# Turning the x blocks of a mixing stage by a VectorE block transpose and SBUF-to-SBUF transfers instead of TensorE

**Profiler page.** How to read it: one execution, slowest core, us unless ns; L and a number is a source line. 1 busy time by engine, 2 the same in 40 slices (tenths; PEclk the granted TensorE clock), 3 DMA queues, 4 the chain that set the end, 5 groups by cost and what they waited for, 6 DMA issues and landing times.

```text
span 863.0 us, 28592 instructions
## 1 busy us (share of the span) xinstructions
PE 803.3 (93%) x12288; PEld 744.7 (86%) x12288; DVE 573.1 (66%) x1068; ACT 458.8 (53%) x881; POOL 330.7 (38%) x390
## 2 busy tenths in 40 slices
PE   2588999999999998899999999999999999999998
PEld 1467788878778786689999999999999999999997
DVE  5678999999999998658256256266356646537444
ACT  6758888888888786454243242252444324234221
POOL 8868788898787853051000000000121221222120
PEclk9979999999999999999999999999999999999999
DMA  8113121111211101110000000010500100100101
GB/s 296 57 54 115 55 57 52 56 48 57 59 44 56 35 22 56 79 57 1 1 1 1 0 0 0 1 48 17 211 1 1 55 1 1 55 0 0 55 1 55
DMA packets 21668, 38.04 MB, mean 44 GB/s; under 512 B 1841, under 2 KB 15665, under 8 KB 21553
## 3 DMA queue, kind: packets, MB, share of 16 engines
q1 hardware_dynamic: 21552, 36.35, 13.0%
HBM read 31.56 MB, written 4.72 MB: 42 GB/s over the span
## 4 chain that ended last, share of the span: by engine, by line
PE 61%; DVE 21%; ACT 7%; issue 7%; POOL 2%; DMA 1%; DVEq 0%; ACTq 0%; POOLq 0%
PE dense_ps L1114 17%; PE dense_ps L1116 17%; PE dense_ps L1115 17%; DVE w_more L697 6%; DVE t L701 5%; DVE state_pair L742 3%; ACT t L481 1%; DVE state L733 1%; DVE yf L746 1%; DVE ul_pair L726 1%; ACT ul_pair L481 1%; PE extra_ps L916 1%; PE front_ps L854 1%; PE z_ps L895 1%; PE z_ps L898 1%
## 5 line engine op out<-in xcount | busy, mean ns | idle before, releaser
L1316 POOL TENSOR_TENSOR vn_f<-vn_f 128x384 f32<-128x384 f32 x24 | 24.5, 1021 | 393.6 <-ACT vn_f L1361 393.6
L1114 PE MATMUL dense_ps<-w_spatial_pair,vn_pair 128*128 128x384 f32 x336 | 112.2, 334 | 0.0
L1115 PE MATMUL dense_ps<-w_spatial_pair,vn_pair 128*128 128x384 f32 x336 | 112.2, 334 | 0.0
L1116 PE MATMUL dense_ps<-w_spatial_pair,vn_pair 128*128 128x384 f32 x336 | 112.2, 334 | 0.0
L697 DVE TENSOR_TENSOR w_more<-t_ps,ident_band_lower 64x256 f16<-64x256 f32 x192 | 79.9, 416 | 3.2 <-PE t_ps L877 0.6
L1557 DVE TENSOR_TENSOR vn_pair<-vn_f,vn_pair 128x384 fp32r<-128x384 f32 x48 | 31.5, 658 | 58.8 <-ACT vn_pair L1323 58.8
L701 DVE STREAM_TRANSPOSE t<-z 128x512 f16<-128x512 f16 x96 | 64.9, 694 | 4.9 <-ACT z L481 4.9
L1114 PEld LDWEIGHTS dense_ps<-w_spatial_pair,vn_pair 128*128 128x128 f32 x336 | 63.1, 188 | 0.0
L1115 PEld LDWEIGHTS dense_ps<-w_spatial_pair,vn_pair 128*128 128x128 f32 x336 | 63.1, 188 | 0.0
L1116 PEld LDWEIGHTS dense_ps<-w_spatial_pair,vn_pair 128*128 128x128 f32 x336 | 63.1, 188 | 0.0
L481 ACT ACTIVATE z<-z_ps 128x256 f16<-128x256 f32 x120 | 44.8, 381 | 28.5 <-PE z_ps L898 28.0
(11 more groups left out here) (229 smaller groups left out, 2567.8 us busy)
## 6 DMA issues: line engine op xcount, KB each, us to landing
qT_in<-in_q SPq DMA_DIRECT2D x24, 256.0 KB, 2.7
k_in<-in_k SPq DMA_DIRECT2D x24, 192.0 KB, 2.4
v_in<-in_v SPq DMA_DIRECT2D x24, 192.0 KB, 2.4
outT<-g_f SPq DMA_DIRECT2D x6, 576.0 KB, 3.1
w_spatial_f<-in_w_spT SPq DMA_DIRECT2D x3, 768.0 KB, 6.1
w_in_f<-in_k SPq DMA_DIRECT2D x3, 576.0 KB, 7.4
x_f<-in_k SPq DMA_DIRECT2D x3, 576.0 KB, 9.5
w_in_f<-in_w_in SPq DMA_DIRECT2D x1, 1536.0 KB, 8.4
```

The source lines that it names most:

```text
L1114: mm(out, lhs(LO), rhs(HI), start=first, stop=False)
L1115: mm(out, lhs(HI), rhs(LO), start=False, stop=False)
L1116: return mm(out, lhs(HI), rhs(HI), start=False, stop=last)
```

**Old kernel.**

- time, median of 3 runs: 865.81 us (864.32 to 868.65)
- the profiled execution: its own time / its span: 864.72 us / 863.0 us
- granted TensorE clock, mean: 0.992
- PE busy: 803.3 us (93%)
- DVE busy: 573.1 us (66%)
- ACT busy: 458.8 us (53%)
- POOL busy: 330.7 us (38%)
- mixing stage in the trace: from about 609 us (first identity matmul) to the end

**Reference program.**

```python
def _moe2_ref(x, w_theta, w_tok_r, w_tok_i, w_ch):      # x: (4, 768, 384)
    theta = x @ w_theta
    cos_t, sin_t = (np.cos(theta), np.sin(theta))
    zr = x * cos_t
    zi = x * sin_t
    yr = np.einsum('ts,bsd->btd', w_tok_r, zr)
    yi = np.einsum('ts,bsd->btd', w_tok_i, zi)
    y = yr + yi
    u = x + y
    return (u + np.maximum(u @ w_ch, 0.0)).astype(np.float32)
```

**Patch.** The identity matmuls, `TOK`, its eviction by ScalarE and the identity's set-up go. VectorE transposes the 32x32 blocks of a 128x384 piece of `xT` in one instruction into a new buffer `xb` (two buffers), two token blocks ahead. SyncE then brings the 32x32 blocks to their places in `xt` by 16 transfers for each token block: 32 partitions by 3 runs of 128 bytes each. A move starts after the transpose and after GpSimd's last read of the same buffer. The semaphore `x_turned` grows by 256 for each block. Theta alternates between banks 7 and 0. The batch loops of VectorE's mixing stage and of SyncE's stores are unrolled.

```diff
-        TH, TOK = ps[:, 7], ps[:, 0]
+        TH = (ps[:, 7], ps[:, 0])
-        ta, tf, xt = (view(vn_f, 8 * DM + i * 2 * DM, (2, DM)) for i in range(3))
+        ta, tf, xt, xb = (view(vn_f, 8 * DM + i * 2 * DM, (2, DM)) for i in range(4))
...
+            def x_move(t):
+                if t >= B * NS:
+                    return
+                r = t % 2
+                sp.wait_ge(x_blocked, t + 1)
+                if t >= 2:
+                    sp.wait_ge(zi_full, PRIME + t - 1)
+                need(sp, x_turned, t * 256)
+                for j in range(4):
+                    to = xt[32 * j:32 * j + 32, r].rearrange("p (k i c) -> p k i c", i=4, c=32)
+                    for i in range(4):
+                        frm = xb[32 * i:32 * i + 32, r].rearrange("p (k j c) -> p k j c", j=4, c=32)
+                        sp.dma_start(to[:, :, i], frm[:, :, j]).then_inc(x_turned, 16)
...
             token_rows(5)
             sp.dma_start(wch_raw[:, LO], rows(wch_dram, 0, KX)).then_inc(ch_in, 16)
+            x_move(0)
+            x_move(1)
             sp.wait_ge(o_prod, PRIME + B * 6)
             token_rows(4)
-
-            with sp.Fori(0, B - 1) as b:
+            x_move(2)
+
+            for b in range(B):
+                for s in range(3, NS + 3):
+                    x_move(b * NS + s)
                 for h in (0, 1):
...
-                    pool.wait_ge(tok_out, PRIME + t + 1)
+                    pool.wait_ge(x_turned, b * (NS * 256) + (s + 1) * 256)
...
-            def turn_x(b, s):
-                t, r = b * NS + s, s % 2
-                act.wait_ge(tok_prod, t + 1)
-                act.wait_ge(zi_full, back(PRIME, t, 1))
-                copy(xt[:, r], TOK[:, 0:DM]).then_inc(tok_out, 1)
...
+            def x_block(t):
+
+                if t >= B * NS:
+                    return
+                (b, n), r = divmod(t, NS), t % 2
+                at = b * S + n * P
+                need(dve, x_turned, (t - 1) * 256)
+                nc.vector.transpose(xb[:, r].rearrange("p (k d) -> p k d", d=P), xT[:, :, at:at + P]).then_inc(x_blocked, 1)
...
                     turn(b, s)
+                    x_block(b * NS + s + 2)
                     z_split(b, s)
...
+            x_block(0)
+            x_block(1)
             turn(0, 0)
+            x_block(2)
             z_split(0, 0)
...
-                pe.wait_ge(tok_out, PRIME + t)
+                pe.wait_ge(t_frac, back(PRIME, t, 1))
                 for k in range(KX):
-                    tok = TOK[:, k * P:k * P + P]
-                    mm(tok, xs[:, LO, k, rows], identr[:], start=True, stop=False)
-                    last = mm(tok, xs[:, HI, k, rows], identr[:], start=False, stop=True)
-                last.then_inc(tok_prod, 1)
-                pe.wait_ge(t_frac, PRIME + t)
-                for k in range(KX):
-                    last = three(mm, TH[:, 0:DM], lambda a: xs[:, a, k, rows], lambda a: wth(a, k),
+                    last = three(mm, TH[s % 2][:, 0:DM], lambda a: xs[:, a, k, rows], lambda a: wth(a, k),
                                  k == 0, k == KX - 1)
                 last.then_inc(th_prod, 1)
```

More of the change, by code:

```diff
@@ L1140, in dense @@
         r1 = m.sb("ln_r1", [P, NS])
-        identf = m.sb("identf2", [P, P])
-        identr = m.sb("identr", [P, P], F32R)
         quarter = m.sb("quarter", [P, 1])
@@ L1214, in dense @@
         o_prod, o_out = m.sem("o_prod"), m.sem("o_out")
-        id_step, id_ready = m.sem("mix_id_step"), m.sem("id_ready")
-        th_prod, tok_prod, tok_out = m.sem("th_prod"), m.sem("tok_prod"), m.sem("tok_out")
+        quarter_made = m.sem("quarter_made")
+        th_prod, x_blocked, x_turned = m.sem("th_prod"), m.sem("x_blocked"), m.sem("x_turned")
         t_round, t_whole, t_frac, t_abs = (m.sem(n) for n in ("t_round", "t_whole", "t_frac", "t_abs"))
@@ L1247, in _ @@
             for primed in (vn_rest, g_out, g_rest, sp_prod, o_prod, v_out, uT_out, g_bias, o_out,
-                           c_prod, zi_full, z_used, z_rest, c_out, tok_out, t_frac, *stored):
+                           c_prod, zi_full, z_used, z_rest, c_out, t_frac, *stored):
                 sp.sem_inc(primed, PRIME)
@@ L1278, in _ @@
             sp.dma_start(wch_raw[:, LO], rows(wch_dram, 0, KX)).then_inc(ch_in, 16)
+            x_move(0)
+            x_move(1)
             sp.wait_ge(o_prod, PRIME + B * 6)
             token_rows(4)
-            with sp.Fori(0, B - 1) as b:
+            x_move(2)
+            for b in range(B):
+                for s in range(3, NS + 3):
+                    x_move(b * NS + s)
                 for h in (0, 1):
-                    sp.wait_ge(c_out, PRIME + b * 6 + h * KX + KX)
-                    dst = out_dram[bass.ds(b, 1)].rearrange("b (k p) t -> p (b k) t", p=P)
-                    sp.dma_start(dst[:, :, cols(h)], ob[:, h]).then_inc(stored[h], 16)
+                    if b < B - 1:
+                        sp.wait_ge(c_out, PRIME + b * 6 + h * KX + KX)
+                        dst = out_dram[b].rearrange("(k p) t -> p k t", p=P)
+                        sp.dma_start(dst[:, :, cols(h)], ob[:, h]).then_inc(stored[h], 16)
             for i, (h, d) in enumerate(tiles):
@@ L1297, in _ @@
             pool.wait_ge(att.x_out, NU)
[L1298 to L1302, removed]
+            nc.gpsimd.memset(quarter[:], float(np.float32(np.pi / 2))).then_inc(quarter_made, 1)
             for i in range(3):
@@ L1325, in x_split @@
             def x_split(b, sem, n):
-                settle(act, id_step, 3)
+                settle(act, quarter_made, 1)
                 act.wait_ge(sem, n)
@@ L1372, in turn @@
             def turn(b, s):
-                turn_x(b, s)
                 turn_waves(b, s)
@@ L1393, in mlp @@
                         wsp_highs(s - 2)
-                if first:
-                    act.wait_ge(id_step, 3)
-                    copy(identr[:], identf[:]).then_inc(id_ready, 1)
                 for i, (d, h) in enumerate(halves):
@@ L1421, in mlp @@
                 for i, (j, h) in enumerate(outs):
-                    if last and i == KX:
-                        turn_x(0, 0)
                     if last and i == KX + 1:
                         turn_waves(0, 0)
-                    settle(act, id_step, 3)
+                    settle(act, quarter_made, 1)
                     act.wait_ge(o_prod, PRIME + b * 6 + i + 1)
@@ L1495, in mlp @@
                         nc.vector.bn_aggr(mv[:, s - 1], stats[:, s - 1]).then_inc(small, 1)
-                settle(dve, id_step, 3)
+                settle(dve, quarter_made, 1)
                 dve.wait_ge(v_stat, b * NS + NS)
@@ L1537, in mlp @@
                         wtok_rests(0)
+            def x_block(t):
[5 more added lines that the diff above has]
+                nc.vector.transpose(xb[:, r].rearrange("p (k d) -> p k d", d=P), xT[:, :, at:at + P]).then_inc(x_blocked, 1)
             def turn(b, s):
-                t, r = b * NS + s, s % 2
+                t, r, th = b * NS + s, s % 2, TH[s % 2][:, 0:DM]
                 dve.wait_ge(z_rest, back(PRIME, 2 * t, 2))
                 dve.wait_ge(th_prod, t + 1)
-                ts(ta[:, r], TH[:, 0:DM], TURN, MAGIC, ALU.mult, ALU.add).then_inc(t_round, 1)
+                ts(ta[:, r], th, TURN, MAGIC, ALU.mult, ALU.add).then_inc(t_round, 1)
                 dve.wait_ge(t_round, t + 1)
@@ L1547, in turn @@
                 dve.wait_ge(t_whole, t + 1)
-                stt(out=tf[:, r], in0=TH[:, 0:DM], scalar=TURN, in1=ta[:, r], op0=ALU.mult, op1=ALU.subtract)\
+                stt(out=tf[:, r], in0=th, scalar=TURN, in1=ta[:, r], op0=ALU.mult, op1=ALU.subtract)\
                     .then_inc(t_frac, 1)
@@ L1591, in mix @@
                     turn(b + 1, 0)
+                    x_block((b + 1) * NS + 2)
                 for d in range(KX):
@@ L1605, in _ @@
             mlp(B - 1, True)
+            x_block(0)
+            x_block(1)
             turn(0, 0)
+            x_block(2)
             z_split(0, 0)
[L1608 to L1611, removed]
+            dve.wait_ge(o_out, PRIME + B * 6)
+            for b in range(B):
+                mix(b, b == 0, b == B - 1)
         @block.tensor
@@ L1625, in theta @@
                 if s == 0:
-                    pe.wait_ge(id_ready, 1)
                     pe.wait_ge(x_rest, (b + B) * KX)
-                pe.wait_ge(tok_out, PRIME + t)
+                pe.wait_ge(t_frac, back(PRIME, t, 1))
                 for k in range(KX):
-                    tok = TOK[:, k * P:k * P + P]
-                    mm(tok, xs[:, LO, k, rows], identr[:], start=True, stop=False)
-                    last = mm(tok, xs[:, HI, k, rows], identr[:], start=False, stop=True)
-                last.then_inc(tok_prod, 1)
-                pe.wait_ge(t_frac, PRIME + t)
-                for k in range(KX):
-                    last = three(mm, TH[:, 0:DM], lambda a: xs[:, a, k, rows], lambda a: wth(a, k),
```

(1 more changed line is left out.)

**Estimate beforehand.** The prediction took TensorE to set the pace where the change acts, the step falling from 8.48 to about 7.8 us. Sum: 865.8 - 16 + 3, about 853 us, range 847 to 880.

**Effect.** Run time went up by 6.3%.

The kernel became slower: 920.37 us (917.69 to 922.28) against 865.44 us before (864.32 to 868.65), a ratio of 1.0632 with a 95% interval of 1.0601 to 1.0662. The profiled execution has a span of 920.6 us against 863.0 us.

What follows compares the result with a forecast made beforehand.

Steps and rivals of the forecast that it cites:

- The price of a block: In TensorE's mixing-stage queue, dropping the six 128-wide transposes was to give back about 0.66 us per token block.
- The factor of 24: Over the mixing stage, all 24 token blocks were to give the saving, about 16 us together.
- 0.43 to 0.54 us for an issue: On SyncE's queue, the 16 transfers of a block were to take 6.9 to 8.6 us, around the 7.8 us step.
- The two rows it was taken from: Issue times in the earlier trace: 0.43 us in the token-weight load, 0.54 us for the SBUF-to-SBUF copy.
- a window of 13.6 us: Between GpSimd's products two steps apart, two buffers leave a move about 13.6 us, against an estimated 10.
- strongest way to the other side: In mixing, 16 strided moves take about 9.6 us a step, SyncE sets the pace: near 890 or 875 us; slower 0.30.
- 3 us for the first moves: Entering the mixing stage, the first moves queue behind the late weight loads: 3 us of waiting charged.
- VectorE's transpose: Between phase work and splitting, where VectorE idles 2.39 us a step: estimated under 1 us, hidden.

**Why the prediction was wrong.**

The main cause of the measured outcome: SyncE issues 16 transfers for each token block at 0.64 us each and waits 1.2 us more for the last to land before it starts on the next block, so a block takes 11.5 us on that queue, while TensorE needed 8.48 us with the identity matmuls and 7.80 without. TensorE then waits. With 8 transfers a block instead of 16, and the same 128-byte runs, the kernel took 860.82 us instead of 920.37; with 16 transfers of a third of the runs it took 914.86. So it is the number of transfers issued, not their runs or bytes. (Both kernels, and the one with a single transfer for each block below, don't bring the 32x32 blocks to their places: they serve for the time alone.)

The points of the prediction (853 us, 847 to 880) one by one:

- It held that the six identity matmuls cost TensorE 0.66 us a block, and that 24 blocks give 16 us. The price of a block was right: with one straight transfer a block the step falls from 8.48 to 7.80 us. The factor of 24 was wrong: that kernel took 860.10 us, 6 us under before (ratio 0.9939, 0.9916 to 0.9962). By its trace, the 12 steps within the batches 1 to 3 give 8.5 us. The five steps of batch 0 give 0.6 us in all instead of 3.3, for there VectorE and ScalarE also split the token weights, and the ring in which VectorE, ScalarE and GpSimd wait for each other takes 8.49 us a step. The three passages through a channel product, two steps each, become 1.8 us longer instead of 4.0 shorter (the last point says why): this is the larger part of what is missing. With 1.0 us more at the start and the end, -8.5 - 0.6 + 1.8 + 1.0 is the -6.4 us between the two spans within rounding. Busy shares hid this: before the change TensorE was busy throughout batch 0 as well (8.50 of 8.50 us from 626 to 634.5), and the ring's 8.49 shows only where TensorE needs less; that the ring was as long before is inferred.
- It took 0.43 to 0.54 us for an issue, so 6.9 to 8.6 us for 16, and its sum charged nothing for them within the stage, though the upper end lay above TensorE's 7.8. This is the step that decided the outcome. The issue measured 0.60 us, with a pitch (from start to start) of 0.64: 10.3 us. The two rows it was taken from were a load of long rows and a copy of one run for each partition; the nearer one, the SBUF-to-SBUF copy, was also the dearer one. Taken with its gap to the next issue (0.58 us from start to start), it would have given 9.3 us, above TensorE's 7.8. Nor was it the one such copy: the kernel before issues a second, of 64 partitions with one run of 512 bytes, right behind it.

```profile
7.65 0.59 SPq L323 DMA_DIRECT2D mask<-mask  x1
8.29 1.12 SPq L289 DMA_DIRECT2D w_in_f<-in_k  x2
```

Its issue takes 0.59 us and the next starts 0.64 us after it: 16 of these are 10.2 us, against 10.3 measured. The price stood in the trace of the kernel before, one row further on.

- It set a window of 13.6 us against 10 us of transport. A latency was compared with the window of two buffers, where a rate had to be compared with the step. All moves go through one queue, one after the other, so two buffers don't overlap their issues; the question was 16 issues against 7.8 us, whatever the window. And the landing came on top of the rate: the diff lets SyncE wait for the block before to land, which the prediction doesn't count. With a semaphore for each buffer, and so without that wait, the step fell to 10.31 us and the kernel to 896.83 (one run).
- Its strongest way to the other side was that the moves take 9.6 us a step: 890 us, or 875 where the channel product lets the queue catch up. The mechanism was the right one, and slower had been given 0.30. Its size was too small: 11.5 us instead of 9.6. The catching up took place. The queue ran on through the channel products (7 blocks in 80.66 us across one), and behind each of them the first steps of the next batch went at TensorE's pace, until the lead was used up:

```profile
709.74 1.01 POOL L1330 TENSOR_TENSOR vn_f<-vn_f 128x384 f32<-128x384 f32 x1 [8.91 <-ACT vn_f L1369]
717.54 1.01 POOL L1330 TENSOR_TENSOR vn_f<-vn_f 128x384 f32<-128x384 f32 x1 [5.82 <-ACT vn_f L1369]
730.31 0.99 POOL L1330 TENSOR_TENSOR vn_f<-vn_f 128x384 f32<-128x384 f32 x1 [10.78 <-DMA vn_f<-vn_f]
```

So the 23 steps from the first block to the last lost 49.85 us in all; 3.0 us in each (11.48 less 8.48) would have been 69.

- It charged 3 us for the first moves, which queue behind the late weight loads. The first product of GpSimd came 6.05 us later, 2.06 of it from before the first move; about 4 remain, near enough.
- It held VectorE's transpose to be under 1 us and hidden. It takes 0.57 us and is hidden within a batch. At the ends of the batches it stands ahead of the low parts that TensorE's channel product waits for: in the kernel with one transfer a block TensorE sat 0.50 and 0.49 us before two of them, and by the distance of the starts (1.29 us for three matmuls of 0.18) each wait cost about 0.75 us. At that passage this is 1.5 us; on average a passage missed the forecast by 1.9. The cause is read from the trace; no run moved the transpose to test it.

**What to carry to other kernels.**

Before work is moved into many small transfers, multiply the pitch at which one queue issues them by their number and compare it with the step of the engine that sets the pace: here 16 x 0.64 us against 7.8. A window of two buffers says nothing about a queue that is too slow. Fewer and wider transfers brought the time back (860.82 us with 8 a block, in a kernel that doesn't put the blocks in place; no run here puts them in place with fewer than 16), and a semaphore for each buffer took the landing out of the queue's rate (896.83). Whether a second engine's queue could issue half of the moves wasn't tried. A saving on the engine that is always busy is worth its price only in those steps where no other ring has the same period: look at each kind of step, not at the mean.

**What the runs showed of the hardware.**

The price of an issue didn't rise with what the transfer held. 32 partitions with three runs of 128 bytes took 0.60 us, 64 partitions with the same runs 0.61, 32 partitions with one run of 384 bytes 0.59, 64 partitions with one run of 512 bytes 0.59, and 128 partitions with one run of 1,536 bytes 0.465. The last landed 2.1 us after its issue began, those of 32 partitions 1.8. What makes the last one cheaper stays open.

The Trainium skill, on the page "DMA: Bandwidth & Descriptors", section "Issuing engines are not separate DMA queues", says that the time a sequencer needs to initiate a DMA is usually small relative to the DMA itself. Here it isn't small: an issue is 0.60 us of the 1.8 us to its landing, and the 16 of a block are 10.3 us of queue.

TensorE's clock fell after some of its waits. In the kernel with 8 transfers a block TensorE had waited 1.95 us at the end of batch 0; the stretches behind it, with the granted clock as the third figure from the end:

```profile
664.00:668.00 4.00, 2.05 (x12) 1.76 (x11) 1.43 (x3) 2.86 (x6) 1.96 (x2) 1.00 0.04 7
668.00:672.00 4.00, 4.00 (x16) 4.00 (x15) 3.96 (x4) 2.17 (x3) 0.00 (x0) 0.57 0.23 37
672.00:680.00 8.00, 8.00 (x48) 8.00 (x47) 6.06 (x13) 2.97 (x6) 0.00 (x0) 1.00 0.03 5
```

For some 3 us the matmuls follow each other in 0.32 us, which is the lower level, 1.2 GHz, instead of 0.17 to 0.18. In the kernel with one transfer a block TensorE waited 1.96 us at the same place, and the stretch behind it was granted 1.00. The kernel after the change has such stretches too (0.58 from 660 to 664 us), and its mean clock is 0.965 against 0.992; while SyncE sets the pace they aren't what ends the wait.
